# Moving the high part of w_in from GpSimd to VectorE in a fused attention and two-MLP kernel

### Which function is being tuned?

```python
def _attn_ref(q, k, v, n_global, n_local):
    B, H, S, D = q.shape                      # 2, 8, 768, 64
    scores = (1.0 / np.sqrt(D)) * np.matmul(q, k.transpose(0, 1, 3, 2))
    ...                                       # keep: 8 global keys, and the last 96 keys
    scores = scores + bias[None]              # -slope of the head * distance
    scores = np.where(keep, scores, -1e9)
    a = np.exp(scores - np.max(scores, axis=-1, keepdims=True))
    a = a / (np.sum(a, axis=-1, keepdims=True) + 1e-09)
    return np.matmul(a, v)

def _moe_ref(x, w_in, w_out):                 # 1536 tokens, 512 -> 2048 -> 512
    h = x @ w_in
    return np.maximum(0.01 * h, h) @ w_out

def _moe2_ref(x, w_in, w_out, a, b):          # the same sizes, a rational activation
    h = x @ w_in
    ...                                       # P of degree 3, Q of degree 2 in h
    return (P / (Q + 1e-6)) @ w_out
```

### What does the change do?

For steps 2 to 47 the tensor_scalar that writes `wi_hi` is issued by DVE instead of POOL, with the same operands and buffers. On DVE it stands at the head of the step before, ahead of `low_qk`, `low_p` and the rest of that step. The pass that writes `wi_lo` stays on POOL in its place and waits for `wi_hi_done` as before. Steps 0, 1 and the whole second MLP keep both passes on POOL.

```diff
@@ gpsimd
             def split_w_in(n):
-                high_w_in(n)
+                if n < 2 or n >= STEPS:
+                    high_w_in(n)
                 low_w_in(n)
@@ vector
+            def high_w_in(n):
+                f = n % NF
+                dve.wait_ge(w_in_s[f], 32)
+                dve.wait_ge(wi_hi_done, n)
+                dve.wait_ge(h_ready, n - 1)
+                dve.tensor_scalar(wi_hi[:, n % 2], w_raw[:, f, 0:512], 1.0, 1.0, ALU.mult, ALU.mult
+                                  ).then_inc(wi_hi_done, 1)
+
             def step(n, attend):
                 j = FIRST + n
+                if 2 <= n + 1 < STEPS:
+                    high_w_in(n + 1)
                 if attend and AHEAD <= j < PAIRS:
                     low_qk(j)
                 if attend and AHEAD < j <= PAIRS:
```

### What does the profiler show before the change?

One profiled execution on the slowest core, in us unless ns is written; L12 is line 12 of the kernel. 1 busy time (PEld: TensorE's weight loads), 2 busy tenths in 40 slices (PEclk: granted clock), 3 DMA queues, 4 the chain that ended last, 5 costly groups with the idle time before them and its releaser, 6 DMA issues.

```text
span 666.6 us, 9696 instructions
## 1 busy us (share of the span) xinstructions
PE 636.8 (96%) x3128; PEld 518.4 (78%) x3128; DVE 439.9 (66%) x1012; ACT 366.4 (55%) x793; POOL 481.1 (72%) x646
## 2 busy tenths in 40 slices
PE   3777999999999999999999999999999999999996
PEld 2666778888788888887888888888888888888885
DVE  4888555555565555554322229988888888888885
ACT  2677444444465455443322227766676666776664
POOL 3898986778777777776776677777766677777652
PEclk9999999999999999999999999999999999999999
DMA  6536841120202020000333330000010000000001
GB/s 142 128 95 153 258 142 34 32 64 0 64 1 64 0 64 1 1 1 5 115 103 93 99 96 0 1 0 1 1 63 2 0 1 1 33 31 1 0 2 63
DMA packets 71865, 32.68 MB, mean 49 GB/s; under 512 B 49792, under 2 KB 66176, under 8 KB 71808
## 3 DMA queue, kind: packets, MB, share of 16 engines
q1 hardware_dynamic: 71808, 32.00, 17.2%
HBM read 28.84 MB, written 3.15 MB: 48 GB/s over the span
## 4 chain that ended last, share of the span: by engine, by line
PE 87%; POOL 7%; DVE 2%; issue 2%; ACT 1%; DMA 1%; DVEq 0%; SPq 0%; POOLq 0%
PE ps L546 39%; PE ps L515 39%; PE ps L460 3%; POOL arena L374 2%; PE ps L470 2%; POOL v_lo L339 2%; PE ps L481 1%; PE ps L482 1%; PE ps L483 1%; POOL v_hi L337 1%; POOL kq L382 1%; POOL arena L388 1%; DMA counts<-in_n_local_dram 1%; PE ps L446 0%; PE ps L447 0%
## 5 line engine op out<-in xcount | busy, mean ns | idle before, releaser
L515 PE MATMUL ps<-xT_hi,wi_hi 128*128 128x512 f32 x384 | 152.8, 398 | 1.2 <-issue 0.9
L515 PE MATMUL ps<-xT_hi,wi_lo 128*128 128x512 f32 x384 | 150.2, 391 | 0.0
L515 PE MATMUL ps<-xT_lo,wi_hi 128*128 128x512 f32 x384 | 149.7, 390 | 0.0
L355 POOL TENSOR_TENSOR wi_lo<-w_raw,wi_hi 128x512 fp32r<-128x512 f32 x96 | 124.4, 1296 | 8.0
L365 POOL TENSOR_TENSOR wo_lo<-w_raw,wo_hi 128x512 fp32r<-128x512 f32 x96 | 124.2, 1294 | 8.0
L350 POOL TENSOR_SCALAR wi_hi<-w_raw 128x512 fp32r<-128x512 f32 x96 | 59.3, 618 | 51.4 <-PE ps L515 51.4
L363 POOL TENSOR_SCALAR wo_hi<-w_raw 128x512 fp32r<-128x512 f32 x96 | 59.8, 623 | 46.4 <-PE ps L546 46.4
L928 DVE TENSOR_TENSOR g_lo<-ps,g_hi 128x512 fp32r<-128x512 f32 x96 | 65.9, 687 | 32.9 <-ACT g_hi L730 32.6
L730 ACT ACTIVATE g_hi<-ps 128x512 fp32r<-128x512 f32 x96 | 57.8, 602 | 51.9 <-DVE ps L922 44.1
L515 PEld LDWEIGHTS ps<-xT_hi,wi_hi 128*128 128x128 f32 x384 | 72.2, 188 | 14.8 <-issue 1.6
L515 PEld LDWEIGHTS ps<-xT_lo,wi_hi 128*128 128x128 f32 x384 | 72.2, 188 | 14.3
(11 more groups left out here) (77 smaller groups left out, 1213.2 us busy)
## 6 DMA issues: line engine op xcount, KB each, us to landing
w_raw<-in_moe_w_in_dram SPq DMA_DIRECT2D x32, 256.0 KB, 3.1
w_raw<-in_moe_w_out_dram SPq DMA_DIRECT2D x32, 256.0 KB, 3.7
arena<-in_q_dram SPq DMA_DIRECT2D x12, 256.0 KB, 2.9
arena<-in_k_dram SPq DMA_DIRECT2D x12, 256.0 KB, 3.6
arena<-in_v_dram SPq DMA_DIRECT2D x12, 256.0 KB, 3.7
out_dram<-arena SPq DMA_DIRECT2D x12, 256.0 KB, 2.1
arena<-in_v_dram SPq DMA_DIRECT2D x10, 192.0 KB, 3.1
arena<-in_v_dram SPq DMA_DIRECT2D x10, 64.0 KB, 1.9
```

Source lines behind the costliest of these rows:

```text
L355: pool.tensor_tensor(wi_lo[:, n % 2], w_raw[:, n % NF, 0:512], wi_hi[:, n % 2].bitcast(F32), ALU.subtract).then_inc(wi_lo_done, 1)
L515: mm = pe.matmul(dst, ws[:, n % 2, w], xs[:, kd, tok], start=i == 0, stop=i == 3 * KD - 1)
```

### What were the times without the change?

| what | value |
|---|---|
| time, median of 3 | 668.25 us (668.22 to 668.27) |
| span of the profiled execution | 666.6 us (no time of its own is listed for it) |
| PE busy | 636.8 us (96%) |
| PEld (weight loads) busy | 518.4 us (78%) |
| POOL busy | 481.1 us (72%) |
| DVE busy | 439.9 us (66%) |
| ACT busy | 366.4 us (55%) |
| chain of waits, by engine | PE 87%, POOL 7%, DVE 2%, issue 2%, ACT 1%, DMA 1% |
| `wi_hi<-w_raw` on POOL, 128x512, x96 | 59.3 us busy, 618 ns each |
| `wi_lo<-w_raw,wi_hi` on POOL, 128x512, x96 | 124.4 us busy, 1296 ns each |
| granted TensorE clock | 1.00 in every stretch |

### Did it help?

The kernel now needs 0.72% more time.

The changed kernel took 672.36 us (median of 4, 672.05 to 673.41); the kernel before, run beside it, 668.24 us (666.46 to 668.27). The ratio is 1.0072, 95% interval 1.0056 to 1.0087, so 4.1 us more by the medians and 4.8 us by the ratio. By its interval the kernel is slower, though by less than 1%.

What follows compares the result with a forecast made beforehand. The prediction took TensorE to bound the kernel where the change acts, with a tight DVE chain in the attention steps. It summed 668.25 + 2.6 (attention steps) - 0.5 (entry) to about 670.4 us, range 668.2 to 677.0.

Steps and rivals of the forecast that it cites:

- the 2.2 us of loss forecast: Whole kernel: 2.6 us lost in the attention steps less 0.5 gained at the entry, from 668.25 to about 670.4 us.
- the forecast's own bounds: Attention steps: a loss of 1 to 3.4 us at two elements per cycle, with waits up to 0.1 us a step.
- a DVE at half this speed: Attention steps: one element per cycle adds 0.60 us per pass, 8 to 10 us with waits; fast mode given 65%.
- the 0.62 us taken off POOL (GpSimd) per step buy nothing: Attention and plain steps: no gain, since PE is busy 59.88 of 60 us and all of 35.00.
- a lighter POOL gives back 0.5 us: Entry to the pipeline: PE has 1.47 us without work in 60, so perhaps 0.5 us is gained.
- 0.12 us of slack: Attention step: pt_lo ends at 220.27, the waiting weight load starts at 220.39; excess 0.04 or 0.32 us per step.
- 1 to 3.4 us for the attention steps, 2.6 in the sum: About 24 steps with full-width pt_lo: 1 us lost, 1 to 3.4 with waits; 2.6 entered in the sum.
- In plain steps nothing waits: Plain steps: the added pass costs nothing, since DVE is busy only 8.35 of 35 us.
- the forecast's three terms: Attention steps 2.6 us lost, entry 0.5 us gained, plain steps nothing.

### Why was the prediction right on the direction and short on the sum?

The kernel became slower, 672.36 against 668.24 us, and the time lay inside the range given (668.2 to 677.0). But the 2.2 us of loss forecast were about half of what came, and they were not made up as forecast. That the time lay in the range is in part luck: at the speed that DVE did have, the forecast's own bounds end at 668.25 + 3.4 = 671.65 us, below every time of the changed kernel (672.05 to 673.41), and the range reached to 677.0 only for a DVE at half this speed. The main cause of the measured loss is the entry to the fused steps, with 2.6 us: an operation moved to another engine takes its place in that engine's order, and there it stands behind work that it does not need.

- *TensorE bounds, so the 0.62 us taken off POOL (GpSimd) per step buy nothing.* Right. With DVE making the high part only for steps 35 to 47, outside the attention, the time was that of the kernel before (ratio 0.9999, 0.9987 to 1.0012).
- *At the entry, where TensorE has idle time, a lighter POOL gives back 0.5 us.* Wrong, and by most. TensorE lost 2.6 us there (from 0.97 us ahead of the kernel before to 1.59 behind it). POOL idled 3.57 us until DVE (VectorE), having finished the first MLP's activation and its low part g_lo for step 0, came to the high-part pass for step 2, and then TensorE waited 1.82 us for wi_lo and 1.14 us for the scaled probabilities. With steps 2 and 3 put back on POOL these waits were gone and the kernel took 670.56 us. Nor does a lighter POOL help where POOL has no idle time: in the kernel before, the pass of step 1 moved to DVE took one wait of 0.5 us away and brought it back at the next product (ratio 1.0004, 0.9992 to 1.0015). The step that failed was to look at how much POOL had to do, and not at when DVE would come to the pass. Steady steps hide this, since POOL has idle time in each of them; the first two do not.
- *In an attention step the chain on DVE through g_lo, low_qk and pt_lo to the weight load of weighted_values has 0.12 us of slack, and the pass overdraws it by 0.04 us at two elements per cycle, or 0.32 at one.* Right: near 220 us a step takes 7.88 us in place of 7.83, and with the pass as a tensor_tensor (0.68 us, one element per cycle) 8.15. The pass took 0.42 us and held the next one back by 0.33, where 0.32 was forecast. The Trainium skill, "VectorE: DVE Perf Modes", section on mode 2×_2P, says fp32 tensor_scalar with both operands in SBUF gets two elements per cycle; the trace agrees, with 0.42 us where the tensor_tensor took 0.68.
- *1 to 3.4 us for the attention steps, 2.6 in the sum.* Within its bounds, but the term in the sum, for which no working is given, was about 1 us too large: in these steps the changed kernel lost 1.2 to 1.7 us against five traces in which they are unchanged, and with only steps 4 to 32 on DVE the loss was 1.8. Over twelve steady steps (197 to 291 us) the mean is 7.89 us in the changed kernel, 7.83 in the kernel before and 7.80 to 7.82 in the four others with these steps unchanged, so 0.05 to 0.09 us a step where 0.04 was forecast; 24 steps of that make 1.3 to 2.2 us. Why unchanged steps differ by up to 0.04 us from trace to trace was not settled. Nor is this chain the only thing in the way: with the pass moved behind pt_lo the time was 673.96 us, since POOL then got wi_hi late and scaled the probabilities late in turn.
- *In plain steps nothing waits.* True of steps 35 to 47, not of step 34. The forecast had no term for it. There TensorE lost 1.1 us. DVE stood still for 2.26 us at the end of the attention branch, its pass for step 34 was behind that, and with this one pass left on POOL the wait was gone. The gap came from the code of a branch that never runs, which the change lengthened: with the new passes left out of that branch, and all that is executed the same, the gap was gone too. No row of the profile before could show this; the diff could.

Added up along the trace of the changed kernel, against that of the kernel before with 64 unused instructions (668.02 us, ratio to before 1.0002): +2.6 us at the entry, +1.6 in the attention steps, +0.1 by TensorE's own pause behind them, +1.1 at the end of the branch, and -1.0 by which it leads before the entry. Of this lead 0.7 us are there at its very first weight load (6.91 us from the start, 7.60 in the kernel before), so they are not an effect of the pass; the cause was not tested. That makes 4.4 us, where the medians differ by 4.1 and the ratio gives 4.8. Against the trace of the kernel before itself it is 3.4, since that execution is 1.0 us slower in and right behind the attention steps than that with the unused instructions. Of the forecast's three terms the one for the attention steps gave it its sign; the one for the entry had the wrong sign, and the end of the branch had none.

### What carries over to other kernels?

When work moves to another engine, look up when that engine will come to it in its own order, and do so for the first and last rounds separately from the steady ones: the entry cost more than 30 steady steps. A steady loop can be priced from one step's timeline to a few hundredths of a microsecond, if one follows the chain until it closes and takes the slack at its tightest wait. In a program with run-time branches, count what an edit adds to the branch that is not taken, look in the new trace for an engine that stands still behind the join of the branches, and keep work that another engine waits for away from the first instructions behind the join.

### What did the runs show of the hardware?

- **A jump can cost 2.2 to 2.4 us on DVE, and code that is never run can bring it about.** The kernel before had no gap, none with 64 more unused instructions, and one of 2.24 us with 192 more; the changed kernel had 2.26 us, 2.27 with 64 more, none once the never-run branch was without the new passes. In the trace of the changed kernel DVE's branch instruction stands at 316.12 and its next instruction at 319.06, in the kernel before at 313.37 and 313.98. TensorE also pauses behind its own branch, in every kernel, for 0.78 to 1.34 us. The Trainium skill, "Runtime: NRT & Kernel Launch", section "Instruction fetch mechanics", says that a taken branch whose target is outside the window of two pages held by the engine has to fetch the page before it goes on. The gaps fit this rule; that a fetch fills them was not seen itself.
- **DVE and POOL keep each other out, in both directions.** In the changed kernel the pass for step 3 came while POOL ran wo_lo (73.97 to 75.25) and took 1.35 us in place of 0.42, ending 0.29 us after it:

```profile
73.97 1.28 POOL L366 TENSOR_TENSOR wo_lo<-w_raw,wo_hi 128x512 fp32r<-128x512 f32 x1
74.19 1.35 DVE L973 TENSOR_SCALAR wi_hi<-w_raw 128x512 fp32r<-128x512 f32 x1
```

  With the pass as a tensor_tensor of two SBUF operands, DVE came first and POOL's operation took 1.79 us in place of 1.28. The Trainium skill, "SBUF — State Buffer", section "SBUF: two separate sides", describes a port pair that whichever starts first holds for its whole instruction, for DVE operations with two ports or two SBUF inputs; the traces agree, but for 0.12 to 0.13 us by which the one held up ends earlier than its own length behind the end of the other. It cost little here, for in 43 of the other 45 passes (median 0.417 us) no operation of POOL ran.
- **The end of an execution can be slower by 1 to 2 us.** In the profiled execution of the changed kernel the last six weight loads of TensorE start 0.38 to 0.43 us apart instead of 0.23, and the granted clock there is 0.50, the 1.2 GHz level, where it is 1.00 (2.4 GHz) before:

```profile
661.00:665.00 4.00, 2.08 (x10) 1.45 (x9) 2.09 (x3) 0.70 (x2) 0.00 (x0) 1.00 0.00 0
665.00:668.00 3.00, 3.00 (x9) 2.19 (x7) 0.00 (x0) 1.69 (x3) 0.00 (x0) 0.50 0.42 165
```

  TensorE had stood idle for 2.31 us before its last twelve loads. It does so in the kernel before too (2.30 us), where in the profiled execution all twelve run at 1.00, so the idle time alone does not decide. The lower clock adds 1.1 us here. It came in some executions of most kernels of this case, the one before among them, and the medians of executions with and without it lie 1.6 to 1.8 us apart for the kernel before, so comparisons of a few tenths of a per cent need several runs of each.
